# Doubling totals moved to a PSUM bank, attention output moved into the scores' bank, in a gated linear attention with two feed-forward layers

## The chip, the cores and the metric

The kernel runs on one core of a Trainium2 chip. That core has five engines that work side by side: TensorE (PE, matmuls), VectorE (DVE), ScalarE (ACT), GpSimd (POOL) and SyncE (SP, which here only issues DMAs). Each runs its own list of instructions in order; they wait for each other through semaphores. The metric is the time of one execution on the device in microseconds (us), taken as a median of runs. Data on the core lies in SBUF or in the eight banks of PSUM, into which TensorE writes its results; a bank holds 512 float32 values in each of 128 partitions.

## The reference

Three layers follow one another. The first is linear attention with a decay for every token, head and channel (4 sequences, 8 heads, 768 tokens, 48 channels a head); the other two are feed-forward layers on 3072 tokens of width 384 with 2048 hidden units.

```python
for t in range(S):                       # attention; state is (B, H, 48, 48)
    kt, vt, rt, wt = k[:, :, t], v[:, :, t], r[:, :, t], w[:, :, t]
    cur = einsum('bhd,bhe->bhde', u[None] * kt, vt)
    y[:, :, t] = einsum('bhd,bhde->bhe', rt, state + cur)
    state = wt[:, :, :, None] * state + einsum('bhd,bhe->bhde', kt, vt)
x = y as (3072, 384)
h = x @ w_in;  x = where(h > 0, h, exp(min(h, 0)) - 1) @ w_out      # layer 0
h = x @ w_in2; x = (h / (1 + exp(-h))) @ w_out2                     # layer 1
```

## The kernel before

**Attention in tiles.** The tokens of a sequence are cut into six tiles of 128. One tile of one sequence (a *batch*, numbered `bt`, four to a tile) holds r, k and w of all eight heads as `rkw[:, par]`: 112 partitions (two heads of 48 channels, with a gap) by three planes of 512 columns (four head pairs by 128 tokens). The decay inside a tile is put into r and k by doubling: for each of seven levels `scale` (L471) multiplies the second halves of blocks of r by the product of the decays of the first halves, and the first halves of k by the product of the second halves. Each level has two DVE instructions. L488 makes the totals of this level, one product for each pair of neighbours; level 0 reads the plane w of `rkw` (512 values give 256), the later levels read the totals of the level before (256 give 128, and so on to 8 give 4), which lie in the SBUF tile `totals`, and the last level writes `tot_c`. L500 then multiplies 512 values of r and k by the totals of the level before (by w itself at level 0). From level 4 on, a copy (L498) first puts the 512 values aside in `e_rk`, from which PE makes the scores between tokens that lie in different blocks of 16.

**Scores, outputs, state.** Two head pairs are a *group* `gr` (two groups a batch). On PE a group has two slots. `multiply` (L774) turns k (L781, into `turned_ps`) and makes 56 small matmuls of scores (L788) into columns 0 to 255 of the two banks `a_ps`; ACT copies them to `a_sb` (`slot0`, L620). `keys_values` and `values` (L794, L806) then make this group's share of the state (into `kv_ps`, columns of bank 1 of `a_ps`) and its output, 96 partitions by 256 columns in the bank `y_ps`; ACT copies the output to `yt` and stores it (`slot1`, L635); DVE updates the state (L511) from `kv_ps`. Scores inside blocks of 16 come from another way: POOL makes products of r and k (L314 to L340) and rescales r and k (L361 to L365), DVE sums them (L447), and they go through HBM into `a_sb`.

**Feed-forward.** A tile of 512 tokens (all four sequences) has 16 steps `f`. For each: `up` is nine matmuls of 512 columns (L841 to L843) into one of two banks `h_ps`; ACT makes the exponential part (L703 to L707), DVE the gate (L554 in layer 0, L557 in layer 1), ACT rounds it (L712), POOL makes the rest (L396, `g_lo`); `down` is nine matmuls (L859 to L863) into three banks `acc_ps`.

**What sets the order.** It is written out by hand. All engines walk through the same steps. First come batches 0 to 3 of tile 0 (groups 0 to 7). Then, in layer 0, every step `f` of PE is `up(f+2)`, one attention slot of a later tile if there is one (`carried_slots`, L916), `down(f)`. A batch takes four slots, s = 0 to 3: multiply, values, multiply, values. On DVE each step is the gate of `f+2`, then for the slot the state update (s = 1 and 3), the doubling of the next batch (levels 0 to 2 at s = 1, levels 3 and 4 at s = 2, levels 5 and 6 at s = 3; L911), and then sums of products (L447). On POOL each step is `g_lo` of `f+2`, a piece of the weights in the first tile (L388), and then products and rescalings for the slot. Layer 1 and the last tile of layer 0 carry no attention. `multiply` waits until all seven levels of its batch are done:

```python
pe.wait_ge(S["dt_chain"], 2 * DOUBLE * (bt + 1))
need(pe, S["a_ready"], gr)
```

Of the kernel before, what the change touches and what calls it, by code (L numbers as in the profile page):

```python
# [23 lines left out]
ALU = mybir.AluOpType  # L24
ACT = mybir.ActivationFunctionType
AX = mybir.AxisListType
# [3 lines left out]
BATCH, HEADS, SEQ, HD = 4, 8, 768, 48  # L30
C = 128
# [17 lines left out]
TOTALS = sum(PAIRS * (C >> n) for n in range(1, DOUBLE))  # L49
# [10 lines left out]
def need(eng, sem, value):  # L60

    if isinstance(value, int) and value <= 0:
        return
    eng.wait_ge(sem, value)


def build(nc, nat_d, dt_d, v_d, u_d, wt_d, id_d, out_d, c_d, x_d, z_d):
    with ExitStack() as ctx:
        def sb(name, shape, dt=F32):
            return ctx.enter_context(nc.sbuf_tensor(name, shape, dt))  # L70

        def bank(name):
            return ctx.enter_context(nc.psum_tensor(name, [128, 512], F32))

        def sem(name):
            return ctx.enter_context(nc.semaphore(name))
# [16 lines left out]
        coef = sb("coef", [128, SUB, SUB])  # L93
        rkw = sb("rkw", [128, 2, 3, PAIRS, C])
        e_rk = sb("e_rk", [128, 2, 3, 2, PAIRS, C // 2])
        totals = sb("totals", [128, TOTALS])
        tot_c = sb("tot_c", [128, 2, PAIRS])
        v_sb = sb("v_sb", [128, 2, PAIRS, VW])
        a_sb = sb("a_sb", [128, 2, HEADS, C])
# [2 lines left out]
        yt = sb("yt", [2 * HD, 2, 2, C])  # L102
# [3 lines left out]
        acc_ps = [bank(f"acc_ps{m}") for m in range(KC)]  # L106


        a_ps = ctx.enter_context(nc.psum_tensor("a_ps", [128, 2, 512], F32))
        turned_ps, kv_ps = a_ps[:, 0, 2 * C:2 * C + 2 * ROWS], a_ps[0:ROWS, 1, 2 * C:2 * C + 4 * HD]  # L110
        y_ps = bank("y_ps")

# [1 line left out]
        nat1_w = g[:].rearrange("p x t -> p (x t)")[:, 0:SUB * HD].rearrange("p (t d) -> p t d", d=HD)  # L116
        xn_pairs = xn[:].rearrange("p x (q t) -> p x q t", q=PAIRS)
        kv_early = [h_ps[j][0:ROWS, 0:4 * HD] for j in range(2)]

        def pair_layout(i, b):  # L120

            return xn_pairs if is_tile(i, 0) and b == 2 else rkw[:, b % 2]

        def natural_layout(half):
# [4 lines left out]
        S = {n: sem(n) for n in (  # L129

            "const_loaded", "nat_loaded", "nat1_loaded", "dt_loaded0", "dt_loaded1", "v_loaded0", "v_loaded1",
            "diag_loaded0", "diag_loaded1", "x_early", "x_loaded", *(f"raw_loaded{x}" for x in range(STAGE)),

            "c_stored", "x_stored0", "x_stored1", "z_stored",

            "zeroed", "pool_chain", "prod_ready", "prod_own", "nat_scaled", "red_done", "dt_chain",
            "levels_done", "ktok_ready", "a_ready", "kv_ready", "s_updated", "y_done", "yt_ready",
# [292 lines left out]
        def _(dve):  # L430
# [35 lines left out]
            def totals_of(n):  # L466

                start = sum(PAIRS * (C >> x) for x in range(1, n))
                return totals[0:ROWS, start:start + PAIRS * (C >> n)]

            def scale(bt, buffer, turn, par, lv):  # L471


                h, done = 1 << lv, 2 * DOUBLE * bt + 2 * lv
                n = PAIRS * C // (2 * h)
                t = buffer[0:ROWS, 2].rearrange("p q t -> p (q t)") if lv == 0 else totals_of(lv)
                t = t.rearrange("p (a b) -> p a b", b=2)
                if lv == 0:
                    dve.wait_ge(S[f"dt_loaded{par}"], 32 * (turn + 1))
                else:  # L480
                    dve.wait_ge(S["dt_chain"], done - 1)
                if lv < DOUBLE - 1:
                    total_out = totals_of(lv + 1)
                else:
                    if not isinstance(bt, int) or bt >= BATCH:
                        need(dve, S["s_updated"], 2 * (bt - 1) + BATCH * PAIRS // 2)
                    total_out = tot_c[0:ROWS, par]
                nc.vector.tensor_tensor(total_out, t[:, :, 0], t[:, :, 1], ALU.mult).then_inc(S["dt_chain"], 1)  # L488
                if lv > 0:
                    dve.wait_ge(S["dt_chain"], done)  # L490

                whole = buffer[0:ROWS, 0]
                rk = bass.AP(whole.tensor, whole.offset + h,
                             [[whole.ap[0][0], ROWS], [PAIRS * C - h, 2], [2 * h, n], [1, h]])
                if lv >= 4:
                    if lv == 4 and isinstance(bt, int) and 2 <= bt < BATCH + 2:
                        dve.wait_ge(S["levels_done"], 2 * (bt - 1))
                    nc.vector.tensor_copy(e_rk[0:ROWS, par, 6 - lv].rearrange("p x q (m h) -> p x (q m) h", h=h), rk)  # L498
                swapped = t.rearrange("p a b -> p b a").unsqueeze(3).broadcast_to([ROWS, 2, n, h])
                nc.vector.tensor_tensor(rk, rk, swapped, ALU.mult).then_inc(S["dt_chain"], 1)  # L500
# [21 lines left out]
            def double(i, b, s):  # L522

                bt = BATCH * i + b
                for ahead, lv in (EARLY_DOUBLINGS if is_tile(i, 0) else DOUBLINGS)[s]:
                    nxt = b + ahead
                    if exists(bt + ahead, BATCH + 1 if is_tile(i, 0) else BATCH * TILES):
                        scale(bt + ahead, pair_layout(i + nxt // BATCH, nxt % BATCH), 2 * i + nxt // 2, nxt % 2, lv)
# [54 lines left out]
            for lv in range(4):  # L583
                scale(0, pair_layout(0, 0), 0, 0, lv)
# [8 lines left out]
            for lv in range(4, 7):  # L593
                scale(0, pair_layout(0, 0), 0, 0, lv)
# [24 lines left out]
        def _(act):  # L619
# [15 lines left out]
            def slot1(gr, turn, i, b, j):  # L635

                act.wait_ge(S["y_done"], gr + 1)
                need(act, S[f"x_stored{j}"], 16 * turn)
                nc.scalar.copy(yt[:, j].rearrange("p q t -> p (q t)"),
                               y_ps[0:2 * HD, 0:2 * C]).then_inc(S["yt_ready"], 1)  # L640
                dst = x_d.rearrange("(p e) (i b t) -> i b e p t", e=2 * HD, b=BATCH, t=C)
                act.wait_ge(S["yt_ready"], gr + 1)
                act.dma_start(dst[i, b, :, 2 * j:2 * j + 2], yt[:, j]).then_inc(S[f"x_stored{j}"], 16)
# [127 lines left out]
        def _(pe):  # L771
            pe.wait_ge(S["const_loaded"], 32)

            def multiply(bt, gr, buffer, par, j):  # L774

                pe.wait_ge(S["dt_chain"], 2 * DOUBLE * (bt + 1))
                need(pe, S["a_ready"], gr)
                if not isinstance(gr, int) or gr > 2 * BATCH:
                    need(pe, S["s_updated"], gr + BATCH * PAIRS // 2)
                for q in range(2):  # L780
                    nc.tensor.transpose(turned_ps[:, ROWS * q:ROWS * q + ROWS], buffer[0:ROWS, 1, 2 * j + q],  # L781
                                              ident[0:ROWS, 0:ROWS])
                for e, (h, m) in enumerate(LEVELS):
                    for x in range(m):
                        for q, a in ((0, 0), (0, 1), (1, 0), (1, 1)):
                            p = 2 * j + q
                            rows = slice(HOFF * a, HOFF * a + HD)
                            ins = nc.tensor.matmul(  # L788
                                a_ps[2 * h * x:2 * h * x + h, a, C * q + 2 * h * x + h:C * q + 2 * h * x + 2 * h],
                                e_rk[rows, par, e, 1, p, h * x:h * x + h], e_rk[rows, par, e, 0, p, h * x:h * x + h],  # L790
                                start=True, stop=True)
                ins.then_inc(S["levels_done"], 1)
# [13 lines left out]
            def values(turn, gr, buffer, par, b, j):  # L806

                pe.wait_ge(S[f"diag_loaded{par}"], 16 * NSUB * (turn + 1))
                first = isinstance(gr, int) and gr < 2 * BATCH
                if not first:  # L810
                    pe.wait_ge(S["s_updated"], gr + 1)
                need(pe, S["yt_ready"], gr)
                for q in range(2):
                    p = 2 * j + q
                    out = y_ps[0:2 * HD, C * q:C * q + C]
                    if not first:
                        nc.tensor.matmul(out, state[0:ROWS, PAIRS * b + p], buffer[0:ROWS, 0, p],
                                         start=True, stop=False)
                    for a in range(2):
                        ins = nc.tensor.matmul(out, v_sb[:, par, p, HD * a:HD * a + 2 * HD], a_sb[:, par, 2 * p + a],  # L820
                                               start=(first and a == 0), stop=(a == 1))
                ins.then_inc(S["y_done"], 1)
# [60 lines left out]
            for gr in range(2 * BATCH):  # L883
                b, j = gr // 2, gr % 2
# [113 lines left out]
```

## Time and profile before

| | us |
|---|---|
| median of 3 runs (1206.66 to 1208.83) | 1206.83 |
| span of the profiled execution | 1203.6 |
| PE busy | 991.8 (82%) |
| DVE busy | 671.0 (56%) |
| POOL busy | 639.9 (53%) |
| ACT busy | 459.5 (38%) |

The profiled execution's span runs from its first to its last instruction; a run's time is taken around the execution, and the median is 3.2 us above this span. The shares are means over very different stretches, so the span has to be read in pieces:

| stretch | what runs there |
|---|---|
| 0 to 127 us | attention of tile 0; its first `up` starts at 127.7 |
| 127 to 726 us | layer 0; up to here its steps carry attention slots of tiles 1 to 5 |
| 726 us to the end | the rest of layer 0 and layer 1, without attention |

In the page's 40 slices PE is busy nine tenths or more from the 25th on, at the full clock; before that it is busy for six to eight tenths, with a granted clock of 0.8 to 0.9 of full speed. The chain of work that ended last gives 60% of the span to PE and 24% to DVE, of which L500 has 10% and L488 has 6%.

### The profile page before, as it was taken

Reading aid. Unit: us, or ns where it says so; the run is one execution under the profiler, and the core shown is the slowest. Engines: PE = TensorE matmul, PEld = TensorE weight load, DVE = VectorE, ACT = ScalarE, POOL = GpSimd, SP = SyncE. Lnnn points to the kernel's source line nnn. Section 1 sums busy time; section 2 is a strip of 40 time slices with the busy share of each in tenths; the row PEclk is TensorE's granted clock in tenths of the full one; section 3 lists DMA queues with packets and bytes.
Section 4 is the critical chain, followed back from the end, with each engine's and each line's share of the span. In section 5 each row is a group of like instructions: output and inputs, shape, how many; then the busy total and the mean of one; then the engine's idle time right before and its main releaser. Section 6 shows DMA issues by size and latency. Waiting matters only on the chain.

```text
span 1203.6 us, 19367 instructions
## 1 busy us (share of the span) xinstructions
PE 991.8 (82%) x6976; PEld 815.1 (68%) x6976; DVE 671.0 (56%) x942; ACT 459.5 (38%) x1037; POOL 639.9 (53%) x422
## 2 busy tenths in 40 slices
PE   0264668677878787878787999999999999999998
PEld 0253556556767566657675888888788888888887
DVE  7999687878787878796978642121211212121211
ACT  2133343343434333344334555454432333233322
POOL 7855688685756566666667323356633333333332
PEclk9998798888989888889898999999999999999999
DMA  8232441332314231414140402113210101010000
GB/s 245 68 68 59 109 123 45 112 72 72 77 37 111 61 85 37 111 35 114 37 111 7 102 11 86 49 40 105 66 53 1 53 0 52 0 52 0 24 3 27
DMA packets 62763, 75.88 MB, mean 63 GB/s; under 512 B 31072, under 2 KB 42720, under 8 KB 61280
## 3 DMA queue, kind: packets, MB, share of 16 engines
q1 hardware_dynamic: 49744, 63.33, 19.8%
q10 hardware_dynamic: 12944, 11.50, 3.4%
q8 instruction: 53, 0.87, 0.3%
q14 instruction: 22, 0.18, 0.1%
HBM read 59.07 MB, written 15.73 MB: 62 GB/s over the span
## 4 chain that ended last, share of the span: by engine, by line
PE 60%; DVE 24%; issue 9%; POOL 3%; DMA 1%; ACT 1%; DVEq 0%; POOLq 0%; ACTq 0%; SPq 0%
DVE rkw L500 10%; PE acc_ps L859 10%; PE acc_ps L861 9%; PE acc_ps L863 9%; PE h_ps L841 9%; PE h_ps L842 9%; PE h_ps L843 9%; DVE totals L488 6%; PE a_ps L788 3%; DVE coef L447 2%; DVE state L511 2%; PE y_ps L820 2%; DVE e_rk L498 1%; DVE g L554 1%; PE a_ps L781 1%
## 5 line engine op out<-in xcount | busy, mean ns | idle before, releaser
L396 POOL TENSOR_TENSOR g_lo<-g,g_hi 128x512 fp32r<-128x512 f32 x192 | 258.0, 1344 | 508.6 <-ACT g_hi L712 508.5
L859 PE MATMUL acc_ps<-g_hi,wout_hi 128*128 128x512 f32 x576 | 243.6, 423 | 0.1
L712 ACT CAST g_hi<-g 128x512 fp32r<-128x512 f32 x192 | 119.2, 621 | 312.2 <-PE acc_ps L863 219.2
L841 PE MATMUL h_ps<-x_hi,win_hi 128*128 128x512 f32 x576 | 228.4, 397 | 11.9 <-DVE x_lo L545 8.4
L861 PE MATMUL acc_ps<-g_lo,wout_hi 128*128 128x512 f32 x576 | 234.0, 406 | 0.0
L863 PE MATMUL acc_ps<-g_hi,wout_lo 128*128 128x512 f32 x576 | 233.5, 405 | 0.0
L557 DVE TENSOR_TENSOR g<-h_ps,g 128x512 f32<-128x512 f32 x96 | 66.3, 691 | 289.2 <-ACT g L703 289.2
L842 PE MATMUL h_ps<-x_lo,win_hi 128*128 128x512 f32 x576 | 225.8, 392 | 0.0
L843 PE MATMUL h_ps<-x_hi,win_lo 128*128 128x512 f32 x576 | 225.1, 391 | 0.0
L500 DVE TENSOR_TENSOR rkw<-rkw,totals 112x512 f32<-112x512 f32 x138 | 179.5, 1301 | 0.0
L781 PE MATMUL a_ps<-ident,rkw 112*128 112x112 f32 x92 | 21.9, 328 | 182.7 <-DVE rkw L500 177.5
L554 DVE SCALAR_TENSOR_TENSOR g<-h_ps,g 128x512 f32<-128x512 f32 x96 | 66.1, 689 | 155.8 <-ACT g L707 154.9
L781 PEld LDWEIGHTS a_ps<-ident,rkw 112*128 112x128 f32 x92 | 12.7, 169 | 194.7 <-issue 132.4
L841 PEld LDWEIGHTS h_ps<-x_hi,win_hi 128*128 128x128 f32 x576 | 109.8, 191 | 38.8 <-issue 13.3
L863 PEld LDWEIGHTS acc_ps<-g_hi,wout_lo 128*128 128x128 f32 x576 | 114.1, 198 | 26.1
L859 PEld LDWEIGHTS acc_ps<-g_hi,wout_hi 128*128 128x128 f32 x576 | 113.8, 198 | 23.3 <-POOL g_lo L396 0.5
L861 PEld LDWEIGHTS acc_ps<-g_lo,wout_hi 128*128 128x128 f32 x576 | 114.5, 199 | 21.7
L842 PEld LDWEIGHTS h_ps<-x_lo,win_hi 128*128 128x128 f32 x576 | 109.9, 191 | 22.8
L843 PEld LDWEIGHTS h_ps<-x_hi,win_lo 128*128 128x128 f32 x576 | 109.3, 190 | 23.4
L447 DVE TENSOR_REDUCE coef<-prod 128x16 f32<-128x768 f32 (+2 forms) x120 | 93.4, 821 | 8.8 <-POOL prod L340 6.0
L703 ACT ACTIVATE g<-h_ps 128x512 f32<-128x512 f32 x96 | 57.4, 598 | 104.0 <-POOL g_lo L396 88.1
L705 ACT ACTIVATE g<-h_ps 128x512 f32<-128x512 f32 x96 | 57.4, 597 | 89.9 <-PE h_ps L843 56.4
(80 smaller groups left out, 1268.1 us busy)
## 6 DMA issues: line engine op xcount, KB each, us to landing
rkw<-dt_dram SPq DMA_DIRECT2D x46, 288.0 KB, 5.1
nat<-nat_dram SPq DMA_DIRECT2D x10, 1152.0 KB, 5.1
stage<-wt_dram SPq DMA_DIRECT2D x20, 384.0 KB, 3.3
v_sb<-v_dram SPq DMA_DIRECT2D x24, 288.0 KB, 5.5
stage<-wt_dram ACTq DMA_DIRECT2D x12, 384.0 KB, 3.1
x_dram<-yt ACTq DMA_DIRECT2D x48, 96.0 KB, 1.8
z_dram<-ys SPq DMA_DIRECT2D x6, 768.0 KB, 3.9
xn<-z_dram SPq DMA_DIRECT2D x6, 768.0 KB, 5.2
```

The lines of the kernel that those rows point to most:

```text
L396: nc.gpsimd.tensor_tensor(g_lo[:, f % 2], g[:, f % 2], g_hi[:, f % 2].bitcast(F32), ALU.subtract).then_inc(S["g_lo_ready"], 1)
L447: return nc.vector.tensor_reduce(dst, src, AX.X, ALU.add)
L488: nc.vector.tensor_tensor(total_out, t[:, :, 0], t[:, :, 1], ALU.mult).then_inc(S["dt_chain"], 1)
L500: nc.vector.tensor_tensor(rk, rk, swapped, ALU.mult).then_inc(S["dt_chain"], 1)
L554: ins = nc.vector.scalar_tensor_tensor(out=gd, in0=h_ps[f % 2][:], scalar=0.0, in1=gd, op0=ALU.max, op1=ALU.subtract)
L712: nc.scalar.copy(g_hi[:, f % 2], g[:, f % 2]).then_inc(S["g_hi_ready"], 1)
L841: nc.tensor.matmul(h_ps[f % 2][:], win_hi[:, p, c, cols], x_hi[:, c], start=(c == 0), stop=False)
L842: nc.tensor.matmul(h_ps[f % 2][:], win_hi[:, p, c, cols], x_lo[:, c], start=False, stop=False)
L843: ins = nc.tensor.matmul(h_ps[f % 2][:], win_lo[:, p, c, cols], x_hi[:, c], start=False, stop=(c == KC - 1))
L859: nc.tensor.matmul(acc_ps[m][:], wout_hi[:, f // 2, f % 2, cols], g_hi[:, f % 2], start=(f == 0), stop=False)
L861: nc.tensor.matmul(acc_ps[m][:], wout_hi[:, f // 2, f % 2, cols], g_lo[:, f % 2], start=False, stop=False)
L863: ins = nc.tensor.matmul(acc_ps[m][:], wout_lo[:, f // 2, f % 2, cols], g_hi[:, f % 2], start=False, stop=(f == FC - 1))
```

## The change

Two edits that belong together, since there are eight banks and all were taken.

The totals move from an SBUF tile to a bank of PSUM of their own (504 of its 512 columns are used). The instruction that makes them, once for each level, was a multiplication of two operands (every other value, and the values between); it becomes one `tensor_reduce` with multiplication over neighbouring pairs, which has one operand. `tot_c`, the last level's result, stays in SBUF. So L500 at levels 1 to 6 reads r and k from SBUF and the totals from PSUM; at level 0 both its operands stay in SBUF.

The bank for this comes from `y_ps`. The output of a group now lies in columns 0 to 255 of bank 0 of `a_ps`, on top of its scores, which ACT has copied away by then. The next group's `multiply`, which writes these columns again, so waits until ACT has copied the output (`yt_ready`), from group 9 on. For groups 0 to 7, where `multiply` of a group stands ahead of `values` of the one before, the output goes to two of the `acc_ps` banks in turn, which nothing else uses yet, and `values` waits for the copy of two groups back, not of one.

The instructions and their order on every engine stay as they were, but for the operation at L488 and the operands and waits named here.

```diff
-        totals = sb("totals", [128, TOTALS])
-        y_ps = bank("y_ps")
+        y_ps = a_ps[0:2 * HD, 0, 0:2 * C]
+        totals = bank("totals")
+        y_early = [acc_ps[j][0:2 * HD, 0:2 * C] for j in range(2)]
+        def y_bank(gr):
+            return y_early[gr % 2] if isinstance(gr, int) and gr < 2 * BATCH else y_ps
@@ scale
-                nc.vector.tensor_tensor(total_out, t[:, :, 0], t[:, :, 1], ALU.mult).then_inc(S["dt_chain"], 1)
+                nc.vector.tensor_reduce(total_out, t, AX.X, ALU.mult).then_inc(S["dt_chain"], 1)
@@ slot1 (ACT)
-                               y_ps[0:2 * HD, 0:2 * C]).then_inc(S["yt_ready"], 1)
+                nc.scalar.copy(yt[:, j].rearrange("p q t -> p (q t)"), y_bank(gr)).then_inc(S["yt_ready"], 1)
@@ multiply (PE)
                 if not isinstance(gr, int) or gr > 2 * BATCH:
+                    need(pe, S["yt_ready"], gr)
                     need(pe, S["s_updated"], gr + BATCH * PAIRS // 2)
@@ values (PE)
-                need(pe, S["yt_ready"], gr)
+                need(pe, S["yt_ready"], gr - 1 if first else gr)
-                    out = y_ps[0:2 * HD, C * q:C * q + C]
+                    out = y_bank(gr)[:, C * q:C * q + C]
```

## Rows read from the trace of the kernel before

**Rows 1.** Waits of PE, longest first: us in total, times, longest one.

```profile
PE a_ps L781 <- DVE rkw L500: 177.5, 20, 50.0
```

**Rows 2.** Stretches: busy time (instructions) of PE, PEld, DVE, ACT, POOL; clock, DMA.

```profile
0.00:127.00 127.00, 38.49 (x618) 31.57 (x618) 111.26 (x131) 33.49 (x121) 82.56 (x51) 0.94 0.44 114
127.00:165.00 38.00, 30.85 (x297) 25.70 (x298) 27.00 (x44) 16.48 (x43) 33.58 (x22) 0.88 0.35 100
165.00:290.00 125.00, 86.29 (x763) 70.20 (x762) 104.83 (x135) 47.97 (x115) 90.18 (x57) 0.84 0.28 72
290.00:412.00 122.00, 97.43 (x830) 79.65 (x829) 96.65 (x138) 47.83 (x121) 78.67 (x50) 0.89 0.30 74
412.00:536.00 124.00, 100.29 (x877) 81.89 (x876) 97.45 (x140) 49.05 (x125) 79.36 (x50) 0.89 0.29 72
660.00:726.00 66.00, 65.98 (x643) 55.44 (x644) 34.96 (x71) 32.65 (x86) 19.67 (x12) 0.96 0.23 52
```

**Rows 3.** Timeline around one PE wait: start, length in us, idle before.

```profile
343.07 3.80 POOL L340 TENSOR_TENSOR prod<-nat 128x1536 f32<-128x1536 f32 x1
...
343.39 4.02 DVE L500 TENSOR_TENSOR rkw<-rkw,totals 112x512 f32<-112x512 f32 x1
...
348.70 0.63 PE L781 MATMUL a_ps<-ident,rkw 112*128 112x112 f32 x2 [7.90 <-DVE rkw L500]
```

**Rows 4.** Durations of single lines: ns minimum/median/maximum, first and last start.

```profile
L500 DVE TENSOR_TENSOR rkw<-rkw,totals x138: 675/686/4031, 13.9 to 706.3; 112x512 f32<-112x512 f32 x138
L511 DVE SCALAR_TENSOR_TENSOR state<-state,tot_c,a_ps x160: 243/264/273, 134.3 to 727.1; 48x48 f32<-48x48 f32 x160
L554 DVE SCALAR_TENSOR_TENSOR g<-h_ps,g x96: 672/692/693, 133.2 to 803.0; 128x512 f32<-128x512 f32 x96
L498 DVE COPY e_rk<-rkw x69: 411/426/2162, 42.8 to 706.0; 112x512 f32<-112x512 f32 x69
```

**Rows 5.** Groups of DVE instructions by shape: busy us, mean ns, idle before.

```profile
L500 DVE TENSOR_TENSOR rkw<-rkw,totals 112x512 f32<-112x512 f32 x138 | 179.5, 1301 | 0.0
...
L447 DVE TENSOR_REDUCE coef<-prod 128x32 f32<-128x1536 f32 x24 | 41.7, 1743 | 6.0 <-POOL prod L340 6.0
...
L500 DVE TENSOR_TENSOR rkw<-rkw 112x512 f32<-112x512 f32 x23 | 26.7, 1160 | 0.0
...
L447 DVE TENSOR_REDUCE coef<-prod 128x4 f32<-128x192 f32 x48 | 13.4, 339 | 0.0
```

**Rows 6.** Stretches, L500 alone: DVE busy (instructions), clock, DMA share, GB/s.

```profile
0.00:127.00 127.00, 44.77 (x35) 0.94 0.44 114
290.00:412.00 122.00, 38.41 (x28) 0.89 0.30 74
```

**Rows 7.** The same stretches, L488 alone.

```profile
0.00:127.00 127.00, 31.49 (x35) 0.94 0.44 114
290.00:412.00 122.00, 17.65 (x28) 0.89 0.30 74
```

**Rows 8.** Timeline of a values slot, the update behind it, and the next multiply.

```profile
356.82 0.54 PE L802 MATMUL a_ps<-v_sb,ktok 128*112 128x96 f32 x4
...
358.43 0.47 PE L859 MATMUL acc_ps<-g_hi,wout_hi 128*128 128x512 f32 x1
...
358.79 0.37 ACT L639 COPY yt<-y_ps 96x256 f32<-96x256 f32 x1 [0.51 <-PE y_ps L820]
...
358.92 1.09 DVE L511 SCALAR_TENSOR_TENSOR state<-state,tot_c,a_ps 48x48 f32<-48x48 f32 x4
...
362.64 0.35 PE L781 MATMUL a_ps<-ident,rkw 112*128 112x112 f32 x2
...
363.87 0.50 PE L859 MATMUL acc_ps<-g_hi,wout_hi 128*128 128x512 f32 x1
```

**Rows 9.** One stretch after that wait, all engines, columns as in rows 2.

```profile
345.00:352.00 7.00, 3.29 (x61) 2.61 (x62) 6.97 (x8) 1.27 (x6) 1.86 (x1) 0.50 0.36 72
```

**Rows 10.** Low parts of the weights on POOL (L388): busy time in one stretch.

```profile
165.00:290.00 125.00, 19.01 (x10) 0.84 0.28 72
```

More of the change, by code:

```diff
@@ L638, in slot1 @@
                 need(act, S[f"x_stored{j}"], 16 * turn)
-                nc.scalar.copy(yt[:, j].rearrange("p q t -> p (q t)"),
-                               y_ps[0:2 * HD, 0:2 * C]).then_inc(S["yt_ready"], 1)
+                nc.scalar.copy(yt[:, j].rearrange("p q t -> p (q t)"), y_bank(gr)).then_inc(S["yt_ready"], 1)
                 dst = x_d.rearrange("(p e) (i b t) -> i b e p t", e=2 * HD, b=BATCH, t=C)
```

## The prediction

> **What bounds the kernel now.** I read the waits of PE first, since PE is the engine that sets the end: one line has nearly all of its waiting time, the first matmul of `multiply` waiting for the doubling on DVE [rows 1] (50.0 of its 177.5 us are the kernel's start). Then the stretches [rows 2]: up to 127 us DVE is busy for 111 us and PE for 38, so DVE's list is the path there; from 165 to 660 us, while layer 0 carries attention, DVE is busy about four fifths of the time and PE too, at a granted clock of 0.84 to 0.89; from 660 to 726 us the same attention slots run, but POOL has only 12 instructions left, and PE is busy for 65.98 of 66 us. After 726 us PE is the bound, and nothing here touches it.
>
> The timeline of one wait shows why [rows 3]: an L500 that is started 0.3 us after a product on POOL takes 4.02 us and ends with it; PE then starts 7.90 us late. By the durations this is waiting, not work [rows 4]: the median L500 takes 686 ns, the longest 4031, the mean 1301 [rows 5]. Two DVE instructions of the same kind of arithmetic that have one operand in PSUM never show it: 160 state updates (state from SBUF, `kv_ps` from PSUM) stay within 243 to 273 ns, 96 gates within 672 to 693 [rows 4], though POOL is busy for most of that time too. The copy to `e_rk`, SBUF to SBUF, does show it (426 median, 2162 at most).
>
> **The change part by part.** *L500 at levels 1 to 6* gets an operand in PSUM, as L511 has. I price it at 692 ns, the gate's median. A tile has 28 L500, of which 4 are level 0 and stay as they are at a mean of 1160 ns [rows 5]: 38.41 us [rows 6] less 4 x 1.16 is 33.8, now 24 x 0.692 = 16.6, so 17.2 us of DVE a tile. In the first stretch, 35 with 5 of level 0: 44.77 - 5.8 = 39.0, now 30 x 0.692 = 20.8, so 18.2 us.
>
> *L488* becomes a reduction. Two reductions on DVE [rows 5] give 1743 - 339 = 1404 ns for 1344 more values, 1.045 ns a value and 138 ns fixed; neither is held up by POOL (24 long ones average 1743). It reads 512, 256, ... 8 values: 0.67, 0.41, 0.27, 0.21, 0.17, 0.15, 0.15, in all 2.03 us a batch. Now it takes 17.65 / 4 = 4.4 us a batch in a tile and 31.49 / 5 = 6.3 in the first stretch [rows 7]: 9.5 us less a tile, 21.3 less at the start. Writing totals to PSUM from DVE has no row. From below I bound it by nothing gained, from above by a second fixed part of 138 ns; of six such writes a batch one stands between the last state update and `multiply`, so 0 to 0.14 us a batch, 3 us in 20 batches. I take 0, since for reading PSUM the rows differ by 6 ns (692 against 686).
>
> The Trainium skill (VectorE: DVE Perf Modes, section "The TRN2 errata — SBUF-src ops pay a fixed extra latency per instruction") speaks against the new place: a DVE instruction with a PSUM source has 120 fixed cycles where one with an SBUF source has 58, which at the page's 0.96 GHz is 65 ns for each. By it the four instructions of levels 5 and 6 would be 0.26 us later a batch, and the sum some 5 us higher. The 6 ns between the medians of the gate and of L500 do not bear it out, so it is left out of the sum.
>
> *The output in the scores' bank* makes `multiply` wait for ACT's copy. Queued behind it on PE are the slot's 56 small matmuls, `down` and the next `up`. The cover: the copy ends at 359.16, the next `multiply` starts at 362.64 [rows 8], with `down` and `up` between. So nothing, while ACT is not 3.5 us later than here; beyond that each microsecond would be one of PE, in up to 79 slots. The early banks in `acc_ps` only take a wait away; nothing else uses them before the first `down`.
>
> *Where the stalls go.* PE's own work is read from rows 8: values 1.61 us (356.82 to 358.43), `down` and `up` 4.21 (to 362.64), `multiply` 1.23 (to 363.87). Two steps are 11.26, a pair of batches (8 steps) 45.0, a tile 90.1, against 122 and 124 now [rows 2]. DVE would need 96.65 - 17.2 - 9.5 = 70 us of these 90, so it is no longer the bound as a sum; what is left is its place in the order. The last leg is state update, then levels 5 and 6: 1.09 + 2 x (0.15 + 0.43 + 0.69) = 3.6 us from 358.92, and PE wants it at 362.64, 3.7 later. It fits if nothing holds up the two copies. They still wait for POOL. Every other batch POOL is then in the three multiplications of a new product, in the other it has just finished a rescaling. I take 1.8 us of waiting in the first case (rest of one multiplication, then part of a `g_lo`), 0.7 in the other, and 0.5 a pair for matmuls at the lower clock: 48.0 a pair, 96 a tile, 96.5 with the rounding of the next x at its end.
>
> The sum, in stretches. *290 to 660 us* (122, 124 and a third like the second): 370 - 3 x 96.5 = **80**. *165 to 290 us* has the weights' low parts on POOL [rows 10], and POOL is busy for 90.2 us of 125; PE's work is 763/877 of a full tile's, 78 us. I take 89, just under what POOL has now, since part of that is POOL waiting for DVE: **36** (bounds 47 and 20). *127 to 165 us* POOL is busy for 33.6 of 38 us, with a chain of products that the change doesn't shorten: **2**. *660 to 726*: **1**. *0 to 127 us*: DVE loses up to 39.5 us, but DVE and POOL wait for each other's products and sums there, POOL is busy for 82.6 us, and level 0, the copies and DVE's own products still meet it; I take half, **20** (10 to 30). In all 139: 1203.6 - 139 = 1064.6, and with the 3.2 us between span and median **1067**.
>
> **The rivals.** *PE never waits.* Copies fit into gaps, as they do from 660 to 726 us. Then 90.5 a tile (98 us), 47 in the first tile, 30 at the start, 3: 178 off, 1029. Against it: POOL's products are what is missing in that stretch.
>
> *The wait moves to the copy.* Each copy is now the instruction that meets POOL, where an L500 stood beside it before. If in every other batch a copy falls behind a whole product (3.6 us) and in the rest loses 1.8, and PE's clock falls each time, as to 0.50 after the wait of rows 3 [rows 9], at which some 4 us of matmuls take nearly twice as long (1.9 us), a pair is 45.0 + 3.6 + 1.8 + 2 x 1.9 = 54.2, a tile 108.4: 45 saved, 20 in the first tile, 12 at the start, 3: 80 off, 1127. For it: L498's 2162 [rows 4].
>
> *The second operand is not the reason.* If DVE is held up by POOL because it reads SBUF at all, a PSUM operand frees nothing, and the reduction reads two values for every product: 508 more a batch, at 1.045 ns 0.53 us, on 24 batches 13 us, nearly all on the doubling that PE waits for: 1203.6 + 11 + 3.2 = 1218, slower than now. It decides from the point where L500's longest time stays above 3 us. Against it stand the 160 updates of at most 273 ns, which read and write SBUF.
>
> **How the numbers follow.** Forecast 0.62, PE never waits 0.12, wait moves to the copy 0.20, not the reason 0.03; 0.03 for what I don't see, of it 0.02 still faster. Faster by over 0.2% (about what a measurement can tell from no change) 0.96, within it 0.01, slower 0.03. The range goes from near the better rival to just past the copy's: 1034 to 1130.
>
> **What would show it.** In the profile after: L500 at levels 1 to 6 with a longest time near 0.7 us and L488 near 2 us a batch; waits of `multiply` for L500 between 127 and 726 us down from some 120 us to about 20, put down to copies where they are left; that stretch about 120 us shorter, the time from 726 us on unchanged; copies whose longest time is still some 2 us. Wrong would be: long L500 as before, waits of `multiply` for ACT's output copy, or a first stretch that shrinks by less than 10 us because POOL takes over.

## The result, and the profile after

The changed kernel takes 1074.69 us (median of four runs, 1072.25 to 1077.01) against 1207.57 us (1206.66 to 1208.83) for the kernel before: a ratio of 0.889, with a 95% interval of 0.887 to 0.892. The forecast was 1067, its range 1034 to 1130. The profiled execution has a span of 1070.4 us, 133.2 less than before; the steps of the prediction summed to 139.

The diff moves line numbers down by five: L488 is now L493, L498 L503, L500 L505, L511 L516, L781 L786; on POOL L340 is L345, L388 L393 and L396 L401.

Where did the 133 us come off? I cut both spans at the same events: the first `up`, the end of each feed-forward tile of layer 0 (the DVE copies of `ys`), the last `values`, the end of layer 0. "Tile n" below is feed-forward tile n with the attention its steps carry.

| stretch | before, us | after, us | gain | predicted |
|---|---|---|---|---|
| start to first `up` | 127.7 | 111.2 | 16.5 | 20 |
| tile 0 | 160.7 | 130.2 | 30.5 | 38 |
| tiles 1 to 3 | 124.2, 124.9, 124.3 | 97.8, 95.1, 95.1 | 85.4 | 80 |
| tile 4 to the last `values` | 64.3 | 63.6 | 0.7 | 1 |
| from there to the end | 477.5 | 477.5 | 0 | 0 |

The same stretches in the trace of after, with columns as in rows 2 (busy time and instructions of PE, PEld, DVE, ACT, POOL; then clock, DMA share, GB/s):

```profile
0.00:111.00 111.00, 36.61 (x618) 30.21 (x618) 91.73 (x132) 33.48 (x121) 77.52 (x51) 0.92 0.52 135
111.00:241.00 130.00, 113.99 (x1029) 93.69 (x1034) 97.89 (x175) 62.90 (x153) 112.02 (x78) 0.89 0.36 94
...
339.20:434.30 95.10, 91.16 (x887) 75.62 (x886) 72.63 (x142) 49.32 (x126) 73.02 (x51) 1.00 0.38 94
...
592.90:1070.00 477.10, 473.09 (x2080) 389.35 (x2078) 100.30 (x148) 183.11 (x302) 177.14 (x131) 1.00 0.12 39
```

In tile 2 (339 to 434 us) DVE has gone from about 97 us of 124 [rows 2] to 72.6 of 95, PE is busy for 91.2 of 95, and the granted clock is 1.00 instead of 0.89. In tile 0 POOL is busy for 112 of 130 us, where it was busy for 124 of 161 with the same 78 instructions; that tile is now the one with most left. Over the whole span POOL's 422 instructions take 606.0 us and took 639.9: so POOL, too, seems to have lost time where the two engines met, which no run tests by itself.

The durations of the lines that changed, in the same form as rows 4 (ns minimum/median/maximum, then first and last start, shapes):

```profile
L505 DVE TENSOR_TENSOR rkw<-rkw,totals x138: 670/675/681, 12.1 to 573.4; 112x512 f32<-112x512 f32 x138
L505 DVE TENSOR_TENSOR rkw<-rkw x23: 682/852/5987, 10.5 to 561.2; 112x512 f32<-112x512 f32 x23
...
L493 DVE TENSOR_REDUCE tot_c<-totals x24: 151/152/158, 42.3 to 572.9; 112x4 f32<-112x8 f32 x24
L493 DVE TENSOR_REDUCE totals<-rkw x23: 677/695/696, 9.9 to 560.5; 112x256 f32<-112x512 f32 x23
...
L503 DVE COPY e_rk<-rkw x69: 426/640/3046, 37.7 to 573.0; 112x512 f32<-112x512 f32 x69
...
L516 DVE SCALAR_TENSOR_TENSOR state<-state,tot_c,a_ps x160: 243/264/273, 117.8 to 594.0; 48x48 f32<-48x48 f32 x160
```

All 138 L505 that read the totals from PSUM lie within 11 ns of each other; before, the same 138 reached 4031 ns. The reductions are as flat. Two groups still vary: level 0 of L505, which has both operands in SBUF (up to 5987), and the copies from SBUF to SBUF, whose median went up from 426 to 640 and whose longest from 2162 to 3046 [rows 4]. Their means, in the form of rows 5:

```profile
L503 DVE COPY e_rk<-rkw 112x512 f32<-112x512 f32 x69 | 63.1, 915 | 0.6
...
L505 DVE TENSOR_TENSOR rkw<-rkw 112x512 f32<-112x512 f32 x23 | 32.4, 1409 | 0.6
```

Before, the means were 653 ns for the copies and 1160 for level 0 [rows 5].

PE's waits for the doubling (us in all, times, longest), to be held against rows 1:

```profile
PE a_ps L786 <- DVE rkw L505: 74.8, 13, 43.7
...
PE a_ps L786 <- DVE state L516: 3.6, 5, 2.1
```

Without the longest, at the kernel's start, 127.5 us in 19 waits became 31.1 in 12. From the first `up` to the last `values` alone, 108.5 us in 16 waits became 21.9 in 10. No wait of `multiply` for ACT's output copy is in the list.

### The profile page after: what moved, and what is told of

Its sections match the earlier page's. It is cut to its first block, busy times and chain, and to the rows that moved or that the text cites. A ratio compares the mean times of both kernels' runs of the same rounds, so it can differ in the third digit from the quotient of the medians.

```text
span 1070.4 us, 19393 instructions
## 1 busy us (share of the span) xinstructions
PE 963.0 (90%) x6976; PEld 795.2 (74%) x6976; DVE 540.8 (51%) x942; ACT 460.6 (43%) x1037; POOL 606.0 (57%) x422
## 4 chain that ended last, share of the span: by engine, by line
PE 71%; DVE 14%; POOL 5%; issue 5%; DMA 3%; ACT 1%; SPq 1%; POOLq 0%; DVEq 0%; ACTq 0%
PE acc_ps L864 11%; PE acc_ps L868 11%; PE acc_ps L866 11%; PE h_ps L846 10%; PE h_ps L848 10%; PE h_ps L847 10%; DVE rkw L505 4%; PE a_ps L793 3%; DVE coef L452 2%; PE a_ps L825 2%; DVE e_rk L503 2%; DMA rkw<-dt_dram 1%; DVE totals L493 1%; POOL prod L345 1%; PE a_ps L822 1%
## 5 line engine op out<-in xcount | busy, mean ns | idle before, releaser
L401 POOL TENSOR_TENSOR g_lo<-g,g_hi 128x512 fp32r<-128x512 f32 x192 | 250.3, 1304 | 421.3 <-ACT g_hi L716 415.8
L864 PE MATMUL acc_ps<-g_hi,wout_hi 128*128 128x512 f32 x576 | 235.3, 409 | 0.1
L868 PE MATMUL acc_ps<-g_hi,wout_lo 128*128 128x512 f32 x576 | 227.7, 395 | 0.0
L866 PE MATMUL acc_ps<-g_lo,wout_hi 128*128 128x512 f32 x576 | 227.4, 395 | 0.0
L868 PEld LDWEIGHTS acc_ps<-g_hi,wout_lo 128*128 128x128 f32 x576 | 109.8, 191 | 23.8
L864 PEld LDWEIGHTS acc_ps<-g_hi,wout_hi 128*128 128x128 f32 x576 | 109.8, 191 | 22.6 <-DVE ys L586 0.5
L866 PEld LDWEIGHTS acc_ps<-g_lo,wout_hi 128*128 128x128 f32 x576 | 110.1, 191 | 20.4
L505 DVE TENSOR_TENSOR rkw<-rkw,totals 112x512 f32<-112x512 f32 x138 | 93.2, 676 | 0.0
L786 PE MATMUL a_ps<-ident,rkw 112*128 112x112 f32 x92 | 19.3, 295 | 78.3 <-DVE rkw L505 74.8
L345 POOL TENSOR_TENSOR prod<-nat 128x1536 f32<-128x1536 f32 x21 | 75.9, 3615 | 7.1 <-DVE coef L452 6.8
```

The lines of the kernel that those rows point to most:

```text
L345: last = ops.tensor_tensor(p.rearrange("p (j i d) -> p j i d", j=4, i=8), nr[:, 8:16].unsqueeze(1).broadcast_to([128, 4, 8, HD]), nk[:, j: ...
L401: nc.gpsimd.tensor_tensor(g_lo[:, f % 2], g[:, f % 2], g_hi[:, f % 2].bitcast(F32), ALU.subtract).then_inc(S["g_lo_ready"], 1)
L864: nc.tensor.matmul(acc_ps[m][:], wout_hi[:, f // 2, f % 2, cols], g_hi[:, f % 2], start=(f == 0), stop=False)
L866: nc.tensor.matmul(acc_ps[m][:], wout_hi[:, f // 2, f % 2, cols], g_lo[:, f % 2], start=False, stop=False)
L868: ins = nc.tensor.matmul(acc_ps[m][:], wout_lo[:, f // 2, f % 2, cols], g_hi[:, f % 2], start=False, stop=(f == FC - 1))
```

## The experiments

All ratios are to the kernel before, run on the same chip. Edits are against the changed kernel, where nothing else is said; lines left out are marked with dots. The theory on trial: DVE instructions that take two operands from SBUF, and copies from SBUF to SBUF, are held up by POOL's products, and the change takes 312 of them out of that. Rivals: DVE was just too long, so that less work in it is the whole gain; or the y bank has a part in it.

### The bank of the output alone

The totals stay in SBUF and are made by the multiplication of before; only the output moves.

```diff
-        totals = bank("totals")
+        totals = sb("totals", [128, 512])
...
-                nc.vector.tensor_reduce(total_out, t, AX.X, ALU.mult).then_inc(S["dt_chain"], 1)
+                nc.vector.tensor_tensor(total_out, t[:, :, 0], t[:, :, 1], ALU.mult).then_inc(S["dt_chain"], 1)
```

> The kernel before with only the second edit: totals in SBUF, made by the multiplication of two operands, the output in the scores' bank and, for the first eight groups, in the accumulators' banks. Theory: multiply's new wait for the output copy is covered by 3.5 us of down and up, so 1207 us within 2. Rival (the shared bank costs or the early banks help): 1210 or more if multiply waits for ACT, 1200 or less if the first stretch is shorter by the wait that was dropped.

Measured: 1208.54 us, ratio 0.9988 (0.9965 to 1.0012); its tiles 1 to 3 take 123.8 to 126.3 us. The added wait costs nothing that can be measured and the early banks bring nothing, as the 3.5 us of cover [rows 8] had it.

### The reduction alone

The totals are made by the reduction, but stay in SBUF; L505 takes both operands from there.

```diff
-        totals = bank("totals")
+        totals = sb("totals", [128, 512])
```

> The changed kernel, but with the totals in an SBUF tile again; the reduction and the output in the scores' bank stay. Theory (a DVE instruction waits for POOL when it reads two operands from SBUF): the reduction with its one operand is free, about 2.1 us a batch, but L505 at levels 1 to 6 waits again, longest time over 3.5 us, mean near 1300 ns; a tile gets back about 9 of the 27 us of DVE time, so a third to a half of the gain: 1140 to 1175 us. Rival A (the reduction alone did it): 1075 us. Rival B (the place of the totals alone did it): 1207 us.

Measured: 1193.85 us, ratio 0.985 (0.983 to 0.987): 16.5 us, 12% of the gain. That is less than the theory's 1140 to 1175 promised, and far from rival A's 1075; rival B's 1207 is nearest, though the 16.5 us are clear of noise. Groups of DVE instructions by shape (busy us, mean ns, idle before), from its trace:

```profile
L505 DVE TENSOR_TENSOR rkw<-rkw,totals 112x512 f32<-112x512 f32 x138 | 207.5, 1503 | 0.0
L503 DVE COPY e_rk<-rkw 112x512 f32<-112x512 f32 x69 | 76.2, 1104 | 0.0
```

The reductions themselves were flat (at most 416 ns for the later levels), so the 168 instructions of the totals were freed. But the mean L505 rose from 1301 [rows 5] to 1503 ns, the copy from 653 to 1104. The wait had not gone; the next instructions in the list that take everything from SBUF took most of it.

### The place alone

L505 reads its second operand from PSUM, where an additional reduction writes it; the totals for the next level are still made by the multiplication in SBUF.

```diff
-                return totals[0:ROWS, start:start + PAIRS * (C >> n)]
+                return totals_sb[0:ROWS, start:start + PAIRS * (C >> n)], totals[0:ROWS, start:start + PAIRS * (C >> n)]
...
-                    total_out = totals_of(lv + 1)
+                    total_out, in_psum = totals_of(lv + 1)
+                    nc.vector.tensor_reduce(in_psum, t, AX.X, ALU.mult).then_inc(S["in_psum"], 1)
...
-                nc.vector.tensor_reduce(total_out, t, AX.X, ALU.mult).then_inc(S["dt_chain"], 1)
+                nc.vector.tensor_tensor(total_out, t[:, :, 0], t[:, :, 1], ALU.mult).then_inc(S["dt_chain"], 1)
                 if lv > 0:
                     dve.wait_ge(S["dt_chain"], done)
+                    dve.wait_ge(S["in_psum"], (DOUBLE - 1) * bt + lv)
+                    t = totals_of(lv)[1].rearrange("p (a b) -> p a b", b=2)
```

> The new kernel, but the totals are made by the multiplication with two SBUF operands as before, into an SBUF tile, for the next level to read; L505 takes its second operand from PSUM all the same, where a second instruction (a reduction of the same totals, SBUF to PSUM) writes it. So L505 at levels 1 to 6 is as in the new kernel, L493 as before, and DVE has six reductions more a batch, about 1.9 us (0.67, 0.41, 0.27, 0.21, 0.17, 0.15). Theory, from the run with the reduction alone (12% of the gain): a wait that one group of instructions is freed of moves on to the next one with two SBUF operands, so the place alone gives far less than the whole: L493's mean rises above its 0.66 us of before, L505 at levels 1 to 6 stays near 0.68, 1150 to 1200 us. Rival: the gains of the two parts add, the reduction alone gave 16, so the place gives the other 117, less at most 1.9 us a batch (38 in 20 batches, 10 if only levels 5 and 6 stand in PE's way): 1095 to 1130 us.

Measured: 1143.49 us, ratio 0.947 (0.944 to 0.950), between the two ranges. From its trace, in the same form:

```profile
L509 DVE TENSOR_TENSOR rkw<-rkw,totals 112x512 f32<-112x512 f32 x138 | 93.9, 680 | 0.8
...
L507 DVE COPY e_rk<-rkw 112x512 f32<-112x512 f32 x69 | 47.6, 690 | 0.0
```

Here the theory fell in its mechanism as well as in its number: nothing took over the waits, neither the multiplications for the totals (123.0 us for 168, 0.73 each; before 129.1, 0.77) nor the copies (690 ns, before 653). DVE's busy time on these lines, summed over the attention:

| us | multiplications or reductions for totals | L505 (all levels) | copies | additional reductions |
|---|---|---|---|---|
| before | 129.1 | 214.3 | 46.3 | |
| reduction alone | 49.6 | 242.1 | 80.7 | |
| place alone | 123.0 | 128.3 | 48.9 | 47.4 |
| both (the change) | 51.7 | 130.9 | 68.0 | |

The reduction alone freed 79.5 us and lost 62.2 of it again to L505 and the copies (27.8 + 34.4). The place alone freed 86.0 and lost 2.6 to the copies. So waits are handed on in one direction here. A plausible reason, argued and not shown: in each level the totals come right before copy and L505, so a multiplication that used to sit out POOL's product no longer does so and copy or L505 meets it; behind a freed L505 comes the next level's multiplication, which had been the first to wait anyway. As to the sum: the place alone gains 65.5 us, to which at most 38 are to be added for the additional reductions (1.9 us a batch in 20 batches), the reduction alone 16.5. That is 82 to 120 of 133, so 13 to 51 us come only when both are there.

### POOL's products made small, before and after

POOL's products and rescalings each work on the first value along every axis, in the kernel before and in the new one, so both leave out most of that work; `g_lo` and the weights stay.

```diff
+            for axis in range(1, len(x.shape)):
+                x = x[(slice(None),) * axis + (slice(0, 1),)]
...
-                            product(pool, nc.gpsimd, half, (b // 2 + ahead) % 2, n)
+                            product(pool, tiny, half, (b // 2 + ahead) % 2, n)
...
-                            rescale(pool, nc.gpsimd, half, n)
+                            rescale(pool, tiny, half, n)
```

Before with small products:

> The kernel before, but every product and rescaling on POOL works on the first value of each axis alone (the scores inside blocks of 16 are left out in that way); order, waits and g_lo and the weights on POOL stay. Theory (DVE's loss is waiting for POOL's long instructions): L500's median stays at 686 ns, its longest falls to about 2 us (behind g_lo or a weight), the tiles run near 93 us, the whole at 1045 to 1090 us. Rival (the doubling is slow of itself, or the stalls come from somewhere else): 1190 to 1207 us.

After with small products:

> The changed kernel with the same small products and rescalings on POOL. Theory (the change and the missing products take away the same loss): within 20 us of the kernel before with small products, 1035 to 1060 us. Rival (two different losses, which add up): 1075 less what the small products gave to the kernel before, below 960 us.

Measured: 1035.58 us (ratio 0.856, 0.855 to 0.858) and 1022.82 us (0.846, 0.843 to 0.848). Both are some 10 us below the ranges expected; the distance between them, 12.8 us, is within the 20 expected. With POOL's products gone the kernel before is faster than the new one with them, and of the change's 133 us only these 12.8 are left, 12.4 of them in tile 0 (120.5 to 108.1 us), where POOL still has the weights. So the gain is there only while POOL works on large operands. By the rival of a list that is too long, it would be there whatever POOL does. What was left of L505 in before with small products, and in after:

```profile
L516 DVE TENSOR_TENSOR rkw<-rkw,totals 112x512 f32<-112x512 f32 x138 | 115.4, 836 | 0.0
...
L514 DVE COPY e_rk<-rkw 112x512 f32<-112x512 f32 x69 | 30.4, 440 | 0.0
```

```profile
L521 DVE TENSOR_TENSOR rkw<-rkw,totals 112x512 f32<-112x512 f32 x138 | 93.5, 678 | 0.0
...
L519 DVE COPY e_rk<-rkw 112x512 f32<-112x512 f32 x69 | 33.7, 488 | 0.6
```

The copies of the second fence also show the price of POOL's presence: 488 ns where the new kernel with all products has a mean of 915.

### The copy as a reduction

If the copies hold the waits now, an instruction that makes the same copy and is not held up should take them away. A reduction over an axis of length 1 copies.

```diff
-                    nc.vector.tensor_copy(e_rk[0:ROWS, par, 6 - lv].rearrange("p x q (m h) -> p x (q m) h", h=h), rk)
+                    nc.vector.tensor_reduce(
+                        e_rk[0:ROWS, par, 6 - lv].rearrange("p x q (m h) -> p x (q m) h", h=h),
+                        rk.unsqueeze(4), AX.X, ALU.add).then_inc(S["copied"], 1)
+                    dve.wait_ge(S["copied"], 3 * bt + lv - 3)
```

> The changed kernel, but the copies to e_rk are made as a reduction over an axis of length 1 (one value a result, about 0.68 us where the free copy takes 0.43), with a wait behind each. Theory (the copy took over the wait for POOL, longest 3.0 us, and the 1.5 to 1.8 us that PE waits in every second batch is that): copies never over 0.75 us, PE's waits of 1.5 to 1.8 us in the tiles fall below 1 us, 8 to 15 us off: 1060 to 1067 us. Rival (the copies' wait has slack, and 0.25 us and a semaphore more for each of 72 copies is what remains): 1075 to 1082 us.

Measured: 1059.86 us, ratio 0.876 (0.874 to 0.878), 15 us better than the change and at the better end of what was expected; PE's longest wait for the doubling in tiles 1 to 3 is 1.1 us. The copies of the version that has this edit too and is told of last, by duration:

```profile
L506 DVE TENSOR_REDUCE e_rk<-rkw x69: 676/686/690, 39.4 to 550.3; 112x512 f32<-112x512 f32 x69
```

The shortest copy was 426 ns, so each instruction got 260 ns longer, and 229 shorter in the mean. The start went from 111.2 to 102.1 us, tiles 1 to 3 gained 0.7 to 1.4 each, tile 0 nothing (130.6): there the longest waits are elsewhere.

### Level 0 through PSUM

Level 0 multiplies by w itself, which lies in SBUF beside r and k. Here half of w at a time is put into free columns of the totals' bank by a reduction of length 1, and r and k are multiplied by that half.

```diff
+                if lv == 0:
+                    part, w_plane = totals[0:ROWS, 256:512], buffer[0:ROWS, 2].rearrange("p q t -> p (q t)")
+                    for x in range(2):
...
+                        nc.vector.tensor_reduce(part, w_plane[:, 256 * x:256 * x + 256].unsqueeze(2), AX.X,
+                                                ALU.add).then_inc(S["w_half"], 1)
...
+                        other = part.rearrange("p (a b) -> p b a", b=2).unsqueeze(3)
+                        nc.vector.tensor_tensor(rk, rk, other, ALU.mult).then_inc(
+                            S["dt_chain" if x else "w_half"], 1)
+                    return
```

With the copies as copies:

> The changed kernel, but the decays that level 0 multiplies with go through PSUM: two halves of 256 values are copied there by a reduction of length 1, and L505 of level 0 becomes two halves with one operand in PSUM; some 1.0 us more DVE work a batch. Theory (the two waits of 5.9 us of level 0 in the first tile cause PE's 5.4 and 5.2 us there): those go, 8 to 12 us off, the other tiles unchanged, 1063 to 1067 us. Rival (POOL bounds the first tile, so nothing is gained there): 1074 to 1080 us.

With the copies as reductions:

> The changed kernel with both: copies as reductions, and level 0 through PSUM, so that no DVE instruction of the doubling reads two operands from SBUF or is a copy. Theory: both gains add, since they lie in different places (level 0 in the first tile, the copies in every second batch): 1048 to 1058 us, PE's waits for the doubling after the start below 6 us in all. Rival (DVE's longer list becomes the path): 1070 to 1080 us.

Measured: 1084.56 us (ratio 0.897, 0.895 to 0.900), slower than the change, and 1058.05 us (0.875, 0.873 to 0.877). Alone it misses its expectation by the same thing as the reduction alone: tile 0 shrinks from 130.2 to 124.2 us, but the copies, whose mean was 915 ns in after, now have the wait, and tiles 1 to 3 are 2.9, 4.8 and 3.6 us longer:

```profile
L504 DVE COPY e_rk<-rkw 112x512 f32<-112x512 f32 x69 | 72.6, 1052 | 0.6
```

With the copies freed as well, the time is just above the range expected and cannot be told from the 1059.86 of the copies alone, and PE waits 15.6 us for the doubling after the start, not less than 6. Tile 0 falls by 10 us (130.6 to 120.7), but the start is 3.5 us longer and tiles 2 and 3 by 1.6 each: four instructions of 422 ns, 1.7 us, stand there for one that has a mean of 1.07 us in the 19 places where the last version keeps it.

So the two edits were put where each pays: all copies, and level 0 only in batches 5 to 8, whose doubling runs in tile 0. The edit is against the version with both:

```diff
+                first_tile = isinstance(bt, int) and 5 <= bt <= 8
...
-                if lv == 0:
+                if lv == 0 and first_tile:
```

> The version in which the copies to e_rk are reductions of length 1 (1059.9 us), and level 0 goes through PSUM in two halves for the four batches of tile 1 alone, which run during tile 0 of layer 0; the kernel's start and all later tiles keep the one L505 of level 0. In the version with all of level 0 through PSUM tile 0 took 120.7 us where the copies alone left 130.6, while the start (105.6 against 102.1) and the three tiles behind (96.2 against 95.1 each) got longer, because the halves add instructions to DVE's list. Theory: the gain and the losses belong to the places where the halves stand. Tile 0 about 121, start about 102, the other tiles about 95: 1047 to 1052 us. Rival: the wait taken from level 0 in tile 0 comes back at DVE's next instruction with two SBUF operands (x_lo, x_hi, the ones of the next tiles): 1056 to 1062.

Measured: 1049.39 us, ratio 0.868 (0.867 to 0.870): the fastest of those with all of POOL's work, as expected, and 25 us below the change. Start 103.2, tile 0 120.0, tiles 1 to 3 94.6, 94.6 and 94.4. Tile 0 in the trace of the copies alone and in this one, columns as before:

```profile
102.10:232.70 130.60, 114.47 (x1056) 93.96 (x1056) 97.33 (x174) 63.52 (x153) 111.15 (x78) 0.92 0.37 94
...
103.20:223.20 120.00, 109.13 (x1056) 89.66 (x1056) 92.18 (x186) 63.98 (x153) 110.98 (x78) 0.95 0.39 103
```

## Why the prediction was right, and where its sizes were off

The mechanism was the one forecast: the totals' place and the single operand took the waits for POOL off the doubling, and PE's waits with them. The sizes erred both ways: the start and tile 0 gave 3.5 and 7.5 us less than forecast, tiles 1 to 3 some 5 more. That these errors cancel in part in the total is luck. (The sum as written gives 1067.8, not 1067.)

**L505 at levels 1 to 6.** Predicted 692 ns each, measured 675: flat, as the gate and the state update were [rows 4]. The rule of the Trainium skill (VectorE: DVE Perf Modes, "The TRN2 errata — SBUF-src ops pay a fixed extra latency per instruction") that was weighed there, 65 ns more for a PSUM source, is not borne out: the median with PSUM is 11 ns below the one of before with SBUF (686). The last reduction, of 8 values, has a median of 152 ns from PSUM and of 148 from SBUF in the run with the reduction alone. Leaving the 65 ns out of the sum was right.

**The reduction.** Predicted 2.03 us a batch; the 28 of tile 2 sum to 8.7 us, 2.2 a batch. Writing to PSUM, which had no row and was bounded by 0 and 0.14 us a batch, can now be read from the run with the reduction alone: at level 0, where only the place of the result differs, the median is 695 ns into PSUM and 686 into SBUF. At the later levels, which also read from the other place, it is 221 and 208. Some 10 ns each; 0 was near.

**Tile 0 was mis-sized: 30.5 for 38.** The prediction put POOL down as the bound there, 89 us for the stretch of 165 to 290 us, just under POOL's 90.2. The same PE instructions now take 94.6 us (147.6 to 242.2), and POOL is busy for only 80.1 of them. What the step lacked is level 0. The prediction kept its L505 at the mean of before, 1160 ns; after has 1409, and in tile 0 two of them take 5.93 and 5.99 us. The timeline of the first (start, length in us):

```profile
139.54 3.51 POOL L345 TENSOR_TENSOR prod<-nat 128x1536 f32<-128x1536 f32 x1
...
142.49 5.93 DVE L505 TENSOR_TENSOR rkw<-rkw 112x512 f32<-112x512 f32 x1
143.01 1.28 POOL L401 TENSOR_TENSOR g_lo<-g,g_hi 128x512 fp32r<-128x512 f32 x1
...
144.25 1.83 POOL L393 TENSOR_TENSOR wout_lo<-stage,wout_hi 128x768 fp32r<-128x768 f32 x1
...
146.04 1.83 POOL L393 TENSOR_TENSOR win_lo<-stage,win_hi 128x768 fp32r<-128x768 f32 x1
...
148.45 0.43 DVE L493 TENSOR_REDUCE totals<-totals 112x128 f32<-112x256 f32 x1
...
160.38 0.63 PE L786 MATMUL a_ps<-ident,rkw 112*128 112x112 f32 x2 [5.40 <-DVE rkw L505]
```

It starts 0.6 us before the end of a product, three more POOL instructions follow that without a gap, and it ends at 148.42, 0.55 us after the last of them; the `multiply` that needs this batch is 5.4 us late. PE waits so twice (5.4 and 5.15 us). The experiments show that level 0 is the cause: through PSUM, it takes 6.0 us off tile 0 while the copies are copies (130.2 to 124.2) and 10.6 once they are reductions (130.6 to 120.0), and the copies by themselves take off nothing. In the last version tile 0 has gained 40.7 (160.7 to 120.0).

**The start: 16.5 for 20.** Its two large terms came as worked out: L505 44.77 [rows 6] to 26.3 us, 18.4 for 18.2; the totals 31.49 [rows 7] to 10.6, 20.9 for 21.3. "I take half" stood for what would be given back, and that has a name now: the 15 copies there take 20.0 us where they took 6.3, 13.7 us. DVE's own rescalings of r and k (L366 to L370) take another 5.6 us more than before (9.8 for 4.2), and DVE is idle for 3.5 us more; what is left is the 16.5. The half itself was a guess. The copy as a reduction returned 9.1 us of the start.

**Tiles 1 to 3: 85 for 80.** Between the PE instructions at which the prediction cut (290 and 660 us) it is 84.0 for 80. The step was right, two of its terms too large. The two steps are again 11.26 us (344.00 to 355.26 between two `values`). In the pair, one wait:

```profile
355.57 1.53 DVE L503 COPY e_rk<-rkw 112x512 f32<-112x512 f32 x1
...
359.77 2.04 POOL L326 TENSOR_TENSOR prod<-prod,nat 128x768 f32<-128x768 f32 x1
...
360.73 1.36 DVE L503 COPY e_rk<-rkw 112x512 f32<-112x512 f32 x1
361.77 1.45 POOL L401 TENSOR_TENSOR g_lo<-g,g_hi 128x512 fp32r<-128x512 f32 x1
...
362.01 0.67 DVE L505 TENSOR_TENSOR rkw<-rkw,totals 112x512 f32<-112x512 f32 x1
...
363.02 0.41 PE L786 MATMUL a_ps<-ident,rkw 112*128 112x112 f32 x2 [1.81 <-DVE rkw L505]
```

The copy at 360.73 ends 0.28 us after the product's multiplication and so a little into `g_lo`, as the prediction had it for every other batch, and PE loses the 1.8 us that it took (1.5 in the next pair). The 0.7 us in the other batches and the 0.5 for a lowered clock are not there: tile 2 has 3.3 us of such waits in all and a granted clock of 1.00. Before, that tile had 23.2 us of these waits; so 19.9 of its 29.8 us are waits, and the other 9.9 are PE's busy time, which fell from 101.1 to 91.2 us for the same matmuls, at a clock of 0.88 and 1.00.

**The rivals.** The wait did move to the copy, but at 1.8 us a pair and not 5.4, so 1127 was not reached; the second operand is the reason, so 1218 was not either. "PE never waits", with 90.5 us a tile and 1029 in all, was not reached by any version with all of POOL's work either; the last one comes nearest (94.4 to 94.6 us a tile, 1049).

**The list of what would show it.** L505 near 0.7, the totals near 2 us a batch, 477.5 us unchanged at the end, no wait for ACT's copy: all there. Between the first `up` and the last `values` the waits of `multiply` for L505 came to 21.9 us where about 20 were forecast, and that stretch is 116.6 us shorter for about 120. The longest copy takes 3.05 us instead of 2.

## What to carry to other kernels

When an instruction on DVE has a median near its shortest time and a maximum several times that, look for the POOL instruction behind which it ends, and give it one operand from PSUM or a one-operand form (a reduction by multiplication over pairs, a reduction of length 1 for a copy). Count the gain only when the instructions that follow it in DVE's list are looked at too: freeing only the first of two in each level gave 12% of the gain, since those behind it took the waits, and freeing only the second gave half. And spend the longer form only where the wait is: with the copies freed, level 0 through PSUM gained 10 us in tile 0 and cost 3.5 at the start and 1.6 in each of two later tiles.

## What the runs showed of the chip that was not expected

- A DVE instruction that has been held up can miss the change from one POOL instruction to the next: two L505 of level 0 waited through four in a row (5.93 us) and through three (5.99, at 196.48), where the prediction reckoned with the rest of one. It is not always so. The copy at 360.73, shown above, got in between two POOL instructions that follow without a gap, and so did L505 of level 0 at 71.49 (1.26 us) and 83.66 (1.21). The POOL instruction behind then took longer: 1.45 us for a `g_lo` with a median of 1.29, 2.28 for L326 with a median of 1.99. What decides which of the two happens is not shown.
- Which DVE instructions are held up agrees with the Trainium skill (SBUF — State Buffer, "Who interferes with whom"): by it an instruction with two SBUF inputs contends with a GpSimd instruction that reads SBUF, and a copy in a mode that takes both of DVE's ports contends too, while one SBUF input or a reduction does not. Here the multiplication of r and k from SBUF alone varies from 682 to 5987 ns and the copy from 426 to 3046; with the totals in PSUM it stays within 670 to 681, and the copy as a reduction within 676 to 690.
- Waits of PE up to 1.8 us did not lower its granted clock (1.00 in tile 2), where one of 7.9 us before [rows 9] and the one of 5.4 us in tile 0 (160.3 to 167.3 us) had 0.50 behind them, the lower of its two levels.
